# Fill matmuls in the waits of the first routing, and large SBUF buffers moved to multiples of 512 and 64 bytes, in a retention + routed experts + gated output kernel

## The chip, the cores and the metric

The kernel runs on one core of one Trainium2 chip. The time is the device time of one launch in microseconds (us). The engines are TensorE (PE in the rows, PEld its weight loads), VectorE (DVE), ScalarE (ACT), GpSimd (POOL) and SyncE (SP, which issues DMAs). They run side by side and meet at semaphores only.

## The reference, cut to what matters

```python
# 1 retention: 4 batches, 8 heads, 768 steps, head size 64
state = gamma * state + outer(k_t, v_t);  y_t = scale * q_t @ state
x = y as 3072 rows of 512
# 2 routing and experts: 8 experts, each takes exactly 384 tokens
logits = x @ w_gate
for idx in argsort(-logits.flatten()):          # highest first
    tok, e = idx // 8, idx % 8
    if assigned[tok] < 0 and counts[e] < 384: assigned[tok] = e; counts[e] += 1
out[mask_e] = relu(x[mask_e] @ w1[e]) @ w2[e]   # 512 -> 1024 -> 512
# 3 gated layer, 512 -> 1536 -> 512
result = (sigmoid(x @ w_gate2) * (x @ w_val)) @ w_out
```

## The kernel before

**Stages.** First the retention over 24 tiles of 128 tokens (`attend_*`); it leaves the rows `xrows` in DRAM and the `logits` in SBUF. Then eight rounds, one for each expert as it fills. A round gathers the expert's 384 rows, multiplies them through `w1`, `w2`, the gate and value layer and `w_out`, and scatters the result. Every product is made of three matmuls with values split into a high and a low part (`three`, L1420 to L1422, moving 384 columns of float32r; `out_products`, L1528 to L1530, 512 columns).

**Routing.** Which expert is full first is found by `visit(vis, i)` on TensorE and `route(vis, i)` on VectorE, in 11 steps that take turns: seven digit steps (`vis` 0 to 6), then `V_TIE` = 7, `V_COUNT` = 8, `V_RANK` = 9, `V_IDS` = 10. In a digit step VectorE compares keys with a ladder (`compare_first`, tile `above_first`, in two halves), TensorE adds up 24 products of 32x8 (L1357) into bank 7, VectorE tests the sums (`reached`) and takes their maximum (`flag_first`), TensorE adds the flags (L1365) and VectorE makes the next `prefix` from it. The routings of rounds 1 to 7 are woven into the matmuls of the round ahead. The routing of round 0 has nothing to be woven into: TensorE, VectorE and then GpSimd, which gathers the rows by their `ids` (three gathers, tile `xg`, each waits for nothing but `ids` and its turn), work one after another, and the matmuls of round 0 can't begin before.

**Around it.** Each engine takes its instructions in the order in which they are written; a waiting instruction holds all that stand behind it on its engine. On TensorE: `attend_tensor`, the 11 visits, `keep_busy(42)`, the transposes of the three gathered thirds (L1403, each waits for its gather), `first_tile_part` (which waits for `xl_ready`, made by ScalarE and VectorE from the transposes), then the rounds. `keep_busy(times)` issues so many matmuls of the table `segment` (192 columns, bfloat16) with `ones` as weights into bank 4, which nobody reads there; it waits for nothing itself.

**Addresses.** `sb` places buffers one behind another. In the built program `resident` begins at byte 28064 of a partition, which leaves 32 when divided by 64, and `ring`, `xh`, `xl`, `hh`, `hl`, `h2h`, `h2l` behind it leave 32 as well. The buffers of the retention are laid over them by `sa`: `qraw`, `kraw`, `vraw`, `dec`, `wr` and `pick` leave 32 too, and since `pick` is 32 bytes long, all from `lparts` on (`ks`, `qT`, `kT`, `att`, `state`, `xrow`, `xTa`) start at multiples of 64.

Of the kernel before, what the change touches and what calls it, by code (L numbers as in the profile page):

```python
# [4 lines left out]
F32 = mybir.dt.float32  # L5
# [8 lines left out]
P = 128  # L14


def retention_moe_glu_kernel(nc, q, k, v, w_router, w1, w2, w_gate, w_val, w_out, decay, out):
# [15 lines left out]
    with ctx:  # L33
        def sb(name, shape, dt):
            return ctx.enter_context(nc.sbuf_tensor(name, shape, dt))
# [24 lines left out]
        TABLES = 8 + 7 + 2  # L60

        RING = 8
        VECTOR_LEAD = 13
        FIRST_PIECES = 5
        STREAMED = KF + 2 * KD + RING
        OUT_STREAMED = STREAMED - KF - 2 * KD
# [6 lines left out]
        EVACUATED = KF + KD  # L73
        assert KF == RING and 2 * KD == RING and OUT_STREAMED <= KG and TT == 3 and RESIDENT % GROUPED == 0 and EARLY % GROUPED == 0

        V_TIE = DIGITS
# [3 lines left out]
        V_IDS = V_RANK + 1  # L80
# [21 lines left out]
        def us(t):  # L102
            return int(t * COLUMNS_PER_US)
# [8 lines left out]
        SPLIT_AFTER = us(5)  # L112
        split_at = {n: used_at[n - RING] + SPLIT_AFTER for n in range(RING, STREAMED)}
        split_at |= {n: max(used_at[n - RING], expert_at + us(1.5 * (n - STREAMED))) + SPLIT_AFTER
                     for n in range(STREAMED, STREAMED + RING)}
        assert list(split_at.values()) == sorted(split_at.values())
# [63 lines left out]
        above = sb("above", [P, U, RADIX], BF16)  # L180
        above_first = nc.alloc_sbuf_tensor_at("above_first", [P, U // FOLD, RADIX, FOLD], BF16, offset=at_above)

        at_big = nc.sbuf_base
        resident = sb("resident", [P, RESIDENT, 2, 512], F32R)
        at_ring = nc.sbuf_base
        ring = sb("ring", [P, RING, 2, 512], F32R)
        xh = sb("xh", [P, KD, CAP], F32R)
# [11 lines left out]
        def placed(name, shape, dt, offset):  # L199
            return nc.alloc_sbuf_tensor_at(name, shape, dt, offset=offset)  # L200
# [96 lines left out]
        if True:  # L297
            at_next = [shared]

            def sa(name, shape, dt=F32):  # L300

                t = placed(name, shape, dt, at_next[0])
                size = 4
                for n in shape[1:]:
                    size *= n
                at_next[0] += size
                assert at_next[0] <= at_end
                return t

            qraw = sa("qraw", [P, C, H, D])  # L310
            kraw = sa("kraw", [P, C, H, D])
            vraw = sa("vraw", [P, C, H, D])
            dec = sa("dec", [P, 2, C, H])
            wr = sa("wr", [P, KD, GROUP])
# [234 lines left out]
            def attend_vector(dve):  # L549
                nc.vector.memset(state[:, :, :, :], 0.0).then_inc(state_cleared, 1)  # L550
                for n in range(VECTOR_LEAD):
                    dve.sem_inc(lead, 1)
# [788 lines left out]
        def _(pe):  # L1341
# [4 lines left out]
            def visit(vis, i):  # L1346
                if vis < V_TIE:

                    first = isinstance(i, int) and i == 0
                    each = 1 if first else FOLD  # L1350
                    for t in range(0, U, each):
                        if t == 0:
                            pe.wait_ge(half_compared, i * DIGITS + vis + 1)
                        if t == U // 2:
                            pe.wait_ge(route_ready, i * (VISITS - 1) + vis + 1)
                        if first:
                            last = nc.tensor.matmul(PS_R[0:RADIX, 0:E], above_first[:, t // FOLD, :, t % FOLD], choice[:, :, t],  # L1357
                                                    start=t == 0, stop=t == U - 1)
                        else:
                            last = nc.tensor.matmul(PS_R[:, 0:FOLD * E], above[:, t:t + FOLD, :].rearrange("p t r -> p (t r)"),  # L1360
                                                    choice[:, :, t:t + FOLD], start=t == 0, stop=t == U - FOLD)
                    last.then_inc(route_done, 1)
                    if first:
                        pe.wait_ge(flagged, vis + 1)
                        nc.tensor.matmul(PS_K[:, 0:1], ones[0:RADIX, :], flag_first[0:RADIX, :], start=True, stop=True).then_inc(flags_added, 1)  # L1365
                    return
                if vis < V_IDS:
                    pe.wait_ge(route_ready, i * (VISITS - 1) + vis + 1)
                if vis == V_TIE:

                    nc.tensor.matmul(PS_R[:, 0:NF], below[:, :], tied[:, :, :].rearrange("p e u -> p (e u)"), start=True, stop=False)
                    nc.tensor.matmul(PS_R[:, 0:NF], ones[:, :], tied_before[:, :, :].rearrange("p e u -> p (e u)"), start=False, stop=True)
                    last = nc.tensor.matmul(PS_K[:, 0:E], ones[:, :], counted[:, :], start=True, stop=True)
                elif vis == V_COUNT:
                    last = nc.tensor.matmul(PS_K[:, 0:E], ones[:, :], counted_fresh[:, :], start=True, stop=True)
                elif vis == V_RANK:

                    nc.tensor.matmul(PS_K[:, 0:U], below[:, :], member[:, :], start=True, stop=False)
                    last = nc.tensor.matmul(PS_K[:, 0:U], ones[:, :], members_before[:, :], start=False, stop=True)
                else:  # L1380
                    pe.wait_ge(onehot_ready, 2 if i == 0 else 2 * (i + 2))
                    if isinstance(i, int) and i == 0:
                        for t in range(U):
                            if t == U // 2:
                                pe.wait_ge(onehot_ready, 4)
                            last = nc.tensor.matmul(PS_R[0:QUAD, 0:2 * BLOCKS], onehot[:, t, :],
                                                    slot_ids[:, t, :, :].rearrange("p n m -> p (n m)"), start=t == 0, stop=t == U - 1)
                    else:
                        for t in range(0, U, QUADS):
                            last = nc.tensor.matmul(PS_R[:, 0:QUADS * 2 * BLOCKS], onehot[:, t:t + QUADS, :].rearrange("p t c -> p (t c)"),  # L1390
                                                    slot_ids[:, t:t + QUADS, :, :].rearrange("p t n m -> p (t n m)"),
                                                    start=t == 0, stop=t == U - QUADS)
                last.then_inc(route_done, 1)

            def keep_busy(times):

                for n in range(times):
                    nc.tensor.matmul(PS_OUT[0][:, 0:NF], ones[:, :], segment[:, :, :].rearrange("p e u -> p (e u)"), start=True, stop=True)

            def transpose_third(j):  # L1400
                pe.wait_ge(third_gathered[j], 16)
                for a in range(KD):
                    last = nc.tensor.transpose(turned_third(j)[:, a, :], xg[:, j, a:DM:KD], ident[:, :])  # L1403
                last.then_inc(xt_done, 1)
# [19 lines left out]
            def one_round(i, follows):  # L1424
                vis, at = [0 if follows else VISITS], [0]

                def step(columns):

                    at[0] += columns
                    while vis[0] < VISITS and visit_at[vis[0]] <= at[0]:  # L1430
                        visit(vis[0], i + 1)
                        vis[0] += 1
# [112 lines left out]
                assert vis[0] == VISITS  # L1545
                out_products(KG - 1)

            for vis in range(VISITS):
                visit(vis, 0)
            keep_busy(42)  # L1550
            transpose_third(0)
            transpose_third(1)
            transpose_third(2)
# [39 lines left out]
```

## Time and profile before

| | us |
|---|---|
| median of 3 runs | 1074.34 (1073.55 to 1075.37) |
| the profiled execution, its own time | 1073.42 |
| its span, first to last instruction | 1071.4 |
| TensorE busy | 1031.9 (96% of the span) |
| VectorE busy | 694.8 (65%) |
| ScalarE busy | 326.7 (30%) |
| GpSimd busy | 121.3 (11%) |

The 2 us between the span and the time lie ahead of the first and behind the last instruction. The granted clock of TensorE, averaged over the span, is 0.981 of full speed; the two levels that it takes are 1.2 and 2.4 GHz (0.50 and 1.00 in the rows). A share of busy time is a mean over stages; what holds the end is told by the chain of waits and by the stretches below.

### The profile page before, as it was taken

How to read it: one execution, taken by the hardware profiler on the slowest of the kernel's cores; microseconds unless marked ns; L12 is line 12 of the kernel's file. 1: busy time of each engine (PE TensorE's matmuls, PEld its weight loads, DVE VectorE, ACT ScalarE, POOL GpSimd, SP SyncE). 2: the span in 40 equal slices, each digit the busy share in tenths (PEclk: the TensorE clock that was granted, in tenths of full speed). 3: DMA queues.
4: the chain of work that ended last, by engine and by line, in shares of the span. 5: the costliest groups of instructions: out<-in, count | busy, mean ns of one | idle time of the engine just before them, and what ended most of it. 6: DMA issues, size and time to landing. Idle time of an engine off the chain costs nothing.

```text
span 1071.4 us, 20371 instructions
## 1 busy us (share of the span) xinstructions
PE 1031.9 (96%) x7289; PEld 963.0 (90%) x7289; DVE 694.8 (65%) x1868; ACT 326.7 (30%) x621; POOL 121.3 (11%) x147
## 2 busy tenths in 40 slices
PE   8999839999999999999999999999999999999996
PEld 7888728989999999999999999999999999999995
DVE  4777768788677657765776577667765677554211
ACT  3222144412342324323332333223322341334110
POOL 3323301145100110010101010101001100110001
PEclk9999958999999999999999999999999999999998
DMA  9999775304330424132413232243214331424000
GB/s 193 215 214 225 171 207 158 108 16 136 77 111 18 128 67 127 34 93 76 138 50 90 79 120 69 61 106 109 80 45 123 90 99 40 126 72 118 1 1 29
DMA packets 197357, 107.71 MB, mean 101 GB/s; under 512 B 81936, under 2 KB 182800, under 8 KB 197264
## 3 DMA queue, kind: packets, MB, share of 16 engines
q1 hardware_dynamic: 193424, 93.94, 33.9%
q0 software_dynamic: 3840, 12.59, 3.8%
q8 instruction: 51, 0.84, 0.3%
q14 instruction: 42, 0.34, 0.1%
HBM read 88.41 MB, written 18.09 MB: 99 GB/s over the span
## 4 chain that ended last, share of the span: by engine, by line
PE 93%; DVE 3%; issue 1%; DMA 1%; SPq 1%; POOL 0%; ACT 0%; DVEq 0%; POOLq 0%; ACTq 0%
PE bank L1420 21%; PE bank L1422 21%; PE bank L1421 21%; PE bank L1529 6%; PE bank L1530 6%; PE bank L1528 6%; PE bank L669 2%; PE bank L739 2%; PE bank L735 2%; PE bank L695 1%; PE bank L702 1%; PE bank L749 1%; PE bank L716 1%; PE bank L1360 1%; PE bank L1357 1%
## 5 line engine op out<-in xcount | busy, mean ns | idle before, releaser
L1420 PE MATMUL bank<-h2h,resident 128*128 128x384 f32 x768 | 261.1, 340 | 0.0
L1422 PE MATMUL bank<-h2h,resident 128*128 128x384 f32 x768 | 257.8, 336 | 0.0
L1421 PE MATMUL bank<-h2l,resident 128*128 128x384 f32 x768 | 257.3, 335 | 0.0
L1420 PEld LDWEIGHTS bank<-h2h,resident 128*128 128x128 f32 x768 | 144.3, 188 | 2.9
L1421 PEld LDWEIGHTS bank<-h2l,resident 128*128 128x128 f32 x768 | 144.3, 188 | 2.9
L1422 PEld LDWEIGHTS bank<-h2h,resident 128*128 128x128 f32 x768 | 144.1, 188 | 0.0
L897 ACT ACTIVATE ring<-ring_raw 128x512 fp32r<-128x512 f32 x192 | 117.7, 624 | 51.6 <-DMA ring_raw<-in_moe_w_out_dram 43.1
L921 ACT ACTIVATE ph<-pf 128x384 fp32r<-128x384 f32 x96 | 50.4, 525 | 257.0 <-DVE pf L1228 257.0
L1237 DVE TENSOR_TENSOR ring<-ring_raw,ring 128x512 fp32r<-128x512 f32 x192 | 128.7, 695 | 0.0
L1228 DVE TENSOR_TENSOR pf<-bank,gate 128x384 f32<-128x384 f32 x96 | 53.4, 557 | 115.6 <-PE bank L1422 107.7
L1232 DVE TENSOR_TENSOR pl<-pf,ph 128x384 fp32r<-128x384 f32 x96 | 55.6, 579 | 56.8 <-ACT ph L921 56.8
L917 ACT ACTIVATE gate<-bank 128x384 f32<-128x384 f32 x96 | 46.9, 489 | 138.5 <-PE bank L1422 138.3
L1420 PE MATMUL bank<-xh,ring 128*128 128x384 f32 (+2 forms) x260 | 88.7, 341 | 0.3 <-DVE hl L1202 0.3
L1420 PE MATMUL bank<-hh,ring 128*128 128x384 f32 x256 | 87.0, 340 | 0.0
L1422 PE MATMUL bank<-xh,ring 128*128 128x384 f32 (+2 forms) x260 | 86.6, 333 | 0.0
L1421 PE MATMUL bank<-xl,ring 128*128 128x384 f32 (+2 forms) x260 | 86.6, 333 | 0.0
L1421 PE MATMUL bank<-hl,ring 128*128 128x384 f32 x256 | 85.7, 335 | 0.0
L1422 PE MATMUL bank<-hh,ring 128*128 128x384 f32 x256 | 85.7, 335 | 0.0
L1530 PE MATMUL bank<-ring,pl 128*128 128x512 f32 x192 | 76.0, 396 | 0.0
L1529 PE MATMUL bank<-ring,ph 128*128 128x512 f32 x192 | 75.8, 395 | 0.0
L851 POOL DMA_INDIRECT xg<-xrows,ids x24 | 23.7, 988 | 454.1 <-DVE ids L1185 417.3
L1528 PE MATMUL bank<-ring,ph 128*128 128x512 f32 x192 | 74.8, 390 | 0.2 <-issue 0.2
(197 smaller groups left out, 1653.1 us busy)
## 6 DMA issues: line engine op xcount, KB each, us to landing
ring_raw<-in_moe_w_dram SPq DMA_DIRECT2D x128, 256.0 KB, 3.1
ring_raw<-in_moe_w_out_dram SPq DMA_DIRECT2D x64, 256.0 KB, 3.0
qraw<-in_q_dram SPq DMA_DIRECT2D x24, 256.0 KB, 4.1
kraw<-in_k_dram SPq DMA_DIRECT2D x24, 256.0 KB, 4.7
vraw<-in_v_dram SPq DMA_DIRECT2D x24, 256.0 KB, 4.8
xrows<-xrow SPq DMA_DIRECT2D x96, 64.0 KB, 2.3
xlaid<-xg SPq DMA_DIRECT2D x7, 768.0 KB, 4.4
zg<-xlaid SPq DMA_DIRECT2D x28, 192.0 KB, 4.7
```

The costliest lines, as they stand in the source:

```text
L897: nc.scalar.activation(ring[:, n % RING, 0, :], ring_raw[n % RING][:, :], ACT.Copy).then_inc(piece_hi, 1)
L917: nc.scalar.activation(gate[:, f % 2, :], bank[2 * (f % 2)][:, 0:CAP], ACT.Sigmoid).then_inc(gate_ready, 1)
L921: nc.scalar.activation(ph[:, f % 2, :], pf[:, f % 2, :], ACT.Copy).then_inc(ph_ready, 1)
L1228: nc.vector.tensor_tensor(pf[:, f % 2, :], bank[2 * (f % 2) + 1][:, 0:CAP], gate[:, f % 2, :], ALU.mult).then_inc(p_ready, 1)
L1232: nc.vector.tensor_tensor(pl[:, f % 2, :], pf[:, f % 2, :], ph[:, f % 2, :].bitcast(F32), ALU.subtract).then_inc(pl_ready, 1)
L1237: nc.vector.tensor_tensor(ring[:, s, 1, :], ring_raw[s][:, :], ring[:, s, 0, :].bitcast(F32), ALU.subtract).then_inc(piece_lo, 1)
L1420: nc.tensor.matmul(ps, wh, xhi, start=start, stop=False)
L1421: nc.tensor.matmul(ps, wh, xlo, start=False, stop=False)
L1422: return nc.tensor.matmul(ps, wl, xhi, start=False, stop=stop)
L1528: nc.tensor.matmul(PS_OUT[j][:, :], ph[:, f % 2, toks], wh, start=f == 0, stop=False)
L1529: nc.tensor.matmul(PS_OUT[j][:, :], ph[:, f % 2, toks], wl, start=False, stop=False)
L1530: last = nc.tensor.matmul(PS_OUT[j][:, :], pl[:, f % 2, toks], wh, start=False, stop=False)
```

## The change

Two things. The first is in the addresses: a buffer `spare` is put in so that `resident` begins at a multiple of 512 (byte 28160 in place of 28064), and with it all large buffers move up by 96 bytes; all of them start at multiples of 512 or at least 64. In the retention `sa` rounds every start up to a multiple of 64, so that `qraw`, `kraw`, `vraw`, `dec`, `wr` and `pick` now leave no rest; the others keep theirs.

The second is on TensorE, in the first routing only: `keep_busy(36)` ahead of the visits, `keep_busy(4)` in each of the seven digit steps between the 24 products and the wait for `flagged`, `keep_busy(5)` behind steps 0 to 5, `keep_busy(18)` behind steps 6, 7, 8 and 9, and `keep_busy(50)` where 42 stood. That is 36 + 28 + 30 + 72 + 8 = 174 matmuls more, each with its weight load. No wait, no semaphore and no instruction of another engine changes.

```diff
+        LINE = 512
+        spare = -nc.sbuf_base % LINE
+        if spare:
+            sb("spare", [P, spare // 4], F32)
         at_big = nc.sbuf_base
+        assert at_big % LINE == 0
...
             def sa(name, shape, dt=F32):
+                at_next[0] += -at_next[0] % 64
                 t = placed(name, shape, dt, at_next[0])
...
                     last.then_inc(route_done, 1)
                     if first:
+                        keep_busy(4)
                         pe.wait_ge(flagged, vis + 1)
...
+            keep_busy(36)
             for vis in range(VISITS):
                 visit(vis, 0)
-            keep_busy(42)
+                if vis < V_TIE - 1:
+                    keep_busy(5)
+                elif vis < V_IDS:
+                    keep_busy(18)
+            keep_busy(50)
             transpose_third(0)
```

TensorE, the end of the retention and the first digit steps, before. `pick,lparts` is the last product of the retention, `choice,above_first` the 24 products of a digit step, `flag_first,ones` the sum of the flags.

```order
L684 MATMUL bank<-pick,lparts 128x8
L1357 MATMUL bank<-choice,above_first 32x8 x24
L1365 MATMUL bank<-flag_first,ones 128x1
L1357 MATMUL bank<-choice,above_first 32x8 x24
L1365 MATMUL bank<-flag_first,ones 128x1
```

The same place after; `segment,ones` are the fill matmuls.

```order
L690 MATMUL bank<-pick,lparts 128x8
L1405 MATMUL bank<-segment,ones 128x192 x36
L1363 MATMUL bank<-choice,above_first 32x8 x24
L1405 MATMUL bank<-segment,ones 128x192 x4
L1372 MATMUL bank<-flag_first,ones 128x1
L1405 MATMUL bank<-segment,ones 128x192 x5
L1363 MATMUL bank<-choice,above_first 32x8 x24
```

Every wait of the digit steps now has fill matmuls ahead of it on TensorE's queue; the products that count keep their order.

TensorE, from the step for ties to the transposes, before:

```order
L1371 MATMUL bank<-tied,below 128x192
L1372 MATMUL bank<-tied_before,ones 128x192
L1373 MATMUL bank<-counted,ones 128x8
L1375 MATMUL bank<-counted_fresh,ones 128x8
L1378 MATMUL bank<-member,below 128x24
L1379 MATMUL bank<-members_before,ones 128x24
L1386 MATMUL bank<-slot_ids,onehot 32x24 x24
L1398 MATMUL bank<-segment,ones 128x192 x42
L1403 MATMUL bank<-ident,xg 128x128 x12
```

and after:

```order
L1405 MATMUL bank<-segment,ones 128x192 x18
L1378 MATMUL bank<-tied,below 128x192
L1379 MATMUL bank<-tied_before,ones 128x192
L1380 MATMUL bank<-counted,ones 128x8
L1405 MATMUL bank<-segment,ones 128x192 x18
L1382 MATMUL bank<-counted_fresh,ones 128x8
L1405 MATMUL bank<-segment,ones 128x192 x18
L1385 MATMUL bank<-member,below 128x24
L1386 MATMUL bank<-members_before,ones 128x24
L1405 MATMUL bank<-segment,ones 128x192 x18
L1393 MATMUL bank<-slot_ids,onehot 32x24 x24
L1405 MATMUL bank<-segment,ones 128x192 x50
```

Four blocks of 18 stand in the four long waits, and the block ahead of the transposes has 50 in place of 42.

## Rows read from the trace of the kernel before

**Rows 1.** The page: TensorE's clock in 40 slices, and the chain by engine

```profile
PEclk9999958999999999999999999999999999999998
PE 93%; DVE 3%; issue 1%; DMA 1%; SPq 1%; POOL 0%; ACT 0%; DVEq 0%; POOLq 0%; ACTq 0%
```

**Rows 2.** Stretches: us, busy PE, PEld, DVE, ACT, POOL, PEclk, DMA share, GB/s

```profile
120.00:130.00 10.00, 7.90 (x131) 6.73 (x128) 6.66 (x14) 0.56 (x2) 1.32 (x2) 1.00 0.63 157
133.00:133.50 0.50, 0.00 (x0) 0.00 (x0) 0.47 (x3) 0.00 (x0) 0.00 (x0) 0.61 0.56 139
140.00:150.00 10.00, 4.99 (x113) 4.30 (x113) 5.61 (x27) 5.55 (x11) 0.00 (x0) 0.50 1.15 298
200.00:300.00 100.00, 99.83 (x567) 93.16 (x566) 75.66 (x187) 30.10 (x57) 34.54 (x27) 1.00 0.29 84
```

**Rows 3.** Timeline of TensorE, digit steps: start, us, line, [idle before <-releaser]

```profile
136.14 0.93 PE L1357 MATMUL bank<-choice,above_first 128*32 128x8 bf16 x24 [4.56 <-DVE above_first L995]
137.50 0.18 PE L1365 MATMUL bank<-flag_first,ones 32*128 32x1 bf16 x1 [0.43 <-DVE flag_first L1017]
138.35 0.96 PE L1357 MATMUL bank<-choice,above_first 128*32 128x8 bf16 x24 [0.67 <-DVE above_first L995]
139.75 0.18 PE L1365 MATMUL bank<-flag_first,ones 32*128 32x1 bf16 x1 [0.43 <-DVE flag_first L1017]
140.60 0.96 PE L1357 MATMUL bank<-choice,above_first 128*32 128x8 bf16 x24 [0.67 <-DVE above_first L995]
```

**Rows 4.** Timeline of TensorE, later steps, fill, transposes, first tile

```profile
153.40 0.34 PE L1371 MATMUL bank<-tied,below 128*128 128x192 bf16 x1 [2.24 <-DVE tied_before L1105]
...
156.04 0.19 PE L1375 MATMUL bank<-counted_fresh,ones 128*128 128x8 bf16 x1 [2.13 <-DVE counted_fresh L1115]
158.91 0.20 PE L1378 MATMUL bank<-member,below 128*128 128x24 bf16 x1 [2.68 <-DVE members_before L1132]
...
161.16 0.49 PE L1386 MATMUL bank<-slot_ids,onehot 128*32 128x24 bf16 x12 [2.02 <-DVE slot_ids L1157]
...
162.43 5.95 PE L1398 MATMUL bank<-segment,ones 128*128 128x192 bf16 x42
168.22 0.67 PE L1403 MATMUL bank<-ident,xg 128*128 128x128 f32 x4
...
170.81 0.75 PE L1403 MATMUL bank<-ident,xg 128*128 128x128 f32 x4 [0.68 <-DMA xg<-xrows,ids]
171.55 0.39 PE L1420 MATMUL bank<-xh,ring 128*128 128x256 f32 x1
```

**Rows 5.** VectorE's ids by the timeline, and the last gather by the chain

```profile
162.53 0.71 DVE L1185 TENSOR_REDUCE ids<-bank 32x3 uint32<-32x6 f32 x4 [0.59 <-PE bank L1386]
167.18 3.59 DMA xg<-xrows,ids
```

**Rows 6.** L1398 by stretch: us, busy PE, PEld, PEclk, DMA share, GB/s

```profile
167.00:167.20 0.20, 0.20 (x3) 0.18 (x2) 0.50 0.61 246
167.20:167.40 0.20, 0.20 (x5) 0.20 (x3) 0.89 0.41 164
```

**Rows 7.** Lines alone: ns min/median/max, window; L1371 in all rounds and in round 0

```profile
L1371 PE MATMUL bank<-tied,below x8: 257/258/340, 153.4 to 895.8; 128*128 128x192 bf16 x8
...
L1371 PE MATMUL bank<-tied,below x1: 340/340/340, 153.4 to 153.4; 128*128 128x192 bf16 x1
...
L1360 PE MATMUL bank<-choice,above x294: 176/177/191, 174.5 to 888.4; 128*128 128x32 bf16 x147
```

**Rows 8.** Timeline of TensorE in round 3: a digit step's six matmuls, and 384-column matmuls

```profile
639.83 0.33 PE L1420 MATMUL bank<-hh,ring 128*128 128x384 f32 x1
...
642.78 0.34 PE L1422 MATMUL bank<-hh,ring 128*128 128x384 f32 x1
642.96 0.32 PE L1360 MATMUL bank<-choice,above 128*128 128x32 bf16 x6
```

**Rows 9.** Weight loads of the retention: L735 (state, multiple of 64), L739 (vraw, rest 32)

```profile
L735 PEld LDWEIGHTS bank<-qT,state x320: 132/137/137, 20.1 to 128.7; 128*64 128x64 f32 x160
...
L739 PEld LDWEIGHTS bank<-att,vraw x384: 132/137/137, 15.1 to 128.9; 128*64 128x64 f32 x192
```

## The prediction, made before the changed kernel ran

> **What bounds the kernel now.** I read the page first: the chain that ended last is 93% TensorE, and TensorE's clock shows one dip, to 0.5 in the seventh of 40 slices [rows 1]. So two questions decide: how fast TensorE streams in the rounds, and what happens in the dip. The stretches answer the first: in the rounds TensorE is busy 99.8 of 100 us, at the full clock (2.4 GHz) [rows 2]. Nothing hidden there can be won by another engine; only TensorE's own rate could change it. They also show the dip: the clock fell within 133.0 to 133.5 us, stayed at 0.50 (1.2 GHz) through the digit steps, where TensorE is busy 4.99 of 10 us, and rose at about 167.2 us, 4.8 us into the 42 fill matmuls [rows 2, 4, 6].
>
> In the dip nobody is saturated. It is one chain of turns: a digit step repeats every 2.25 us (138.35 to 140.60), of which TensorE's 24 products hold 0.96 us and the flag sum 0.18 us; the rest is VectorE and handing over [rows 3]. The chain goes on through four later steps [rows 4], the `ids` at 162.53, three gathers one behind the other, and a last gather that takes 3.59 us from its issue at 167.18 [rows 5] and lands when the last transpose starts, at 170.81; the first tile starts at 171.55 and from there TensorE is dense [rows 4]. So the time follows the moment of `ids` one for one, and whatever doesn't move `ids` or the density behind 171.55 is worth nothing.
>
> **Part 1: the fill itself.** A fill matmul has 192 columns: 160 ns at 1.2 GHz, 80 ns at 2.4. The block of 42 bears that out: 4.8 us at the low level are 30 of them, the other 12 at 80 ns give 1.0, together 5.8 and the drain of the last, against 5.95 in the row [rows 4, 6]. At the high level the blocks fit their waits:
> - 36 x 80 ns = 2.9 us in a wait of 4.56 [rows 3].
> - In a digit step, 4 x 80 = 0.32 us between the last product and the flag sum. The products' last start is 0.96 - 0.18 = 0.78 us behind their first, 139.13, and the flag sum starts at 139.75: room 0.62 [rows 3].
> - 5 x 80 = 0.40 us between the flag sum's start and the next products: 140.60 - 139.75 = 0.85 room [rows 3].
> - 18 x 80 = 1.4 us in waits of 2.24, 2.13, 2.68 and 2.02 [rows 4].
> - 50 x 80 = 4.0 us in place of 5.95; the transposes then wait for their gathers alone. The first one may gain a few tenths, which is worth nothing since the third is last.
>
> So the fill costs nothing as long as the clock is high. It goes to bank 4, which VectorE doesn't read then, and no other queue is touched: 0 us. If the cover is gone (fill at 160 ns) it is priced as rival 1.
>
> **Part 2: what the higher clock gives.** Only TensorE's pieces of the chain shrink.
> - The 24 products. Now (0.96 - 0.18) / 23 = 34 ns from one to the next. No row shows this form at the high level. Bound on one side: the clock doesn't matter since the reads with strides hold it, 34 ns, gain 0. On the other: everything halves, 17 ns, gain 0.39 us a step. Nearest row: the same digit step in later rounds, whose moving operand reads `choice` with the same stride, at the high clock: six matmuls in 0.32 us with 0.177 for one [rows 7, 8], (0.32 - 0.177) / 5 = 29 ns. I take 29: 23 x 5 ns = 0.12 us a step, 0.8 us for seven.
> - The step for ties: two matmuls of 192 columns, 340 ns now against 258 at the high level [rows 7]; first matmul and the hand to the next, 2 x 0.08 = 0.16 us.
> - Lone small matmuls (flag sums, count, rank): they last 0.18 to 0.20 us now [rows 3, 4], and a small one in the rounds at the high clock 0.177 [rows 7]. So 0.01 to 0.02 each, ten of them: 0.15 us. The count's is hidden behind VectorE's own work anyway.
> - The last step's 24 products: (0.49 - 0.18) / 11 = 28 ns already at the low clock [rows 4]; gain at most 0.1 us, I take 0.05.
> Sum: 0.8 + 0.16 + 0.15 + 0.05 = 1.2 us earlier `ids`; with the bounds of the first item 0.35 to 3.1 us.
>
> For the 24 products the Trainium skill ("TensorE: Matmul & The Clock Gate", section "Wait — 56ns, not 53.3ns?") has a floor: start to start never falls below about 25 ns, however small the matmul. By it the gain would be an estimated 23 x 9 ns = 0.21 us a step, 1.45 for seven. The rows lie above that floor (28 and 29 ns) and agree with it; it would put the 17 ns bound out of reach.
>
> **Part 3: the addresses.** All big operands of the rounds go from a rest of 32 to multiples of 64. What TensorE does with such a rest in its weight loads can be read in the retention: loads of `state` (rest 0) and `vraw` (rest 32) have the same 137 ns [rows 9]. For the moving side at one column a cycle no row shows a multiple of 64, so that is rival 3. DMAs: in the rounds they hide behind TensorE (share 0.29 of the time [rows 2]); on the path stands only the last gather, 3.59 us [rows 5], most of it latency; a change of a few tenths either way is all I allow. I take 0.
>
> **The sum.** The profiled execution, 1073.42 with its span of 1071.4, becomes 1072.2; the median of the runs shown stands 0.92 above the profiled one, so 1074.34 - 1.2 = 1073.1 us. What can be told from no change is about 0.2%, 2.15 us: faster means below 1072.2, slower above 1076.5.
>
> **Rival 1: the clock doesn't hold in the digit steps, and the fill is what delays them (slower).** Before, TensorE was busy 79% of the stretch 120 to 130 and the clock held; it fell after the stretch behind it, in which TensorE was nearly idle; 50% busy did not bring it back [rows 2]. With the fill a step of about 2.1 us would hold 0.85 (products) + 0.32 + 0.18 + 0.40 us, that is 80%, which speaks for holding. Against it: 1.6 us stay empty between the 36 and the first products, and the products are tiny. If it falls, a fill costs 160 ns: 4 of them need 0.64 us of a room of 0.62, 5 need 0.80 of 0.85; with the hand-over about 0.12 us late each step, 0.8 us in seven; blocks of 18 need 2.9 us against 2.24 and 2.13, 1.4 us more. It decides from the point at which 9 fills (1.44 us) fill the room of 1.47. But a queue that is always full brings the clock up within about 5 us, as in [rows 4, 6], so the last two steps are spared. Together +2.2 us: 1076.5; with all seven steps 0.25 late and no recovery +4.
>
> **Rival 2: the clock falls behind the block of 50.** It ends at about 161.3 + 4.0 = 165.3, the first transpose can start at about 166.7, and until the last one three transposes of 0.7 us stand in 5 us. If the clock falls there, the first tile runs at 1.2 GHz until it rises again: 4.8 us at half speed [rows 4, 6] lose 2.4 us against the 1.2 gained: 1075.5. For it: before, the clock fell after about 1.5 us with nothing and little ahead of that [rows 2, 3]. Against: here dense work stands ahead.
>
> **Rival 3: the addresses speed TensorE's streams.** In a round a 384-column matmul follows the next in (642.78 - 639.83) / 17 = 173.5 ns [rows 8], while 384 columns at 2.4 GHz are 160. The code issues 8 x 480 - 12 = 3828 of them, and 864 of 512 columns. If the 13.5 ns are the price of the rest of 32: 52 us, and with the longer ones in proportion about 67: 1006 us. Against: a price of 8% is as well that of the form (float32r), and the weight loads don't feel the rest [rows 9].
>
> **Rival 4: the addresses help DMAs on the path.** The Trainium skill ("DMA: Bandwidth & Descriptors", section "How a descriptor splits into AXI transactions") says that a descriptor which doesn't start at a multiple of 256 bytes fetches bytes that it doesn't use. No row here shows the effect. As a mechanism of this kernel: the gather's 3.59 us and the loads ahead of the first retention tiles (TensorE is busy from the start only in part) could win 1 us together, with the 1.2 of the clock 1072.1.
>
> **How the numbers follow.** The clock holds and the steps shrink, nothing else: 0.70, time 1073.1, own range 1071.2 to 1074.2 by the bounds and the spread of runs. Rival 1: 0.12. Rival 2: 0.06. Rival 3: 0.06. Rival 4: 0.06. Range for 8 in 10: 1070.8 to 1076.0; left out are rival 3, the upper half of rival 1 and the tails. Faster: rival 3, half of rival 4, a sixth of the first case (17 to 22 ns products): 0.22. Slower: half of rival 1, a little of rival 2: 0.08. Same: 0.70.
>
> **What would show each step.** Granted clock 1.00 from 130 to 170; the digit step's period 2.25 falls to about 2.1, its 24 products from 0.96 to about 0.84 us; the step for ties 0.26 in its first matmul; `ids` about 1.2 us earlier, and the first 256-column matmul by as much; 173.5 ns between the matmuls of the rounds as before. Wrong would be: a clock of 0.50 with idle time of zero ahead of the flag sums (rival 1), 0.50 at the first tile (rival 2), another spacing in the rounds (rival 3), an unchanged `ids` at a high clock (34 ns held by the reads).

## The result, and the profile after

The changed kernel takes 1075.73 us (median of 22 runs, 1075.26 to 1077.27), the kernel before 1074.05 (22 runs, 1073.24 to 1075.37) on the same chips: ratio 1.0015, 95% interval 1.0010 to 1.0021. That is 1.7 us slower where 1.2 us faster was forecast. It lies inside the range and under the 0.2% that counted as a difference, but the sign is wrong, and the interval lies wholly above 1. The profiled execution took 1076.29 us.

The page of the kernel after: TensorE's clock in 40 slices (answers to [rows 1]), the main queue, and three loads of the retention with KB each and median us from issue to landing.

```profile
PEclk9999969999999999999999999999999999999998
...
q1 hardware_dynamic: 193424, 93.94, 31.7%
...
qraw<-in_q_dram SPq DMA_DIRECT2D x24, 256.0 KB, 3.5
kraw<-in_k_dram SPq DMA_DIRECT2D x24, 256.0 KB, 4.2
vraw<-in_v_dram SPq DMA_DIRECT2D x24, 256.0 KB, 4.3
```

The dip in the seventh slice is nearly as deep as before. The loads are shorter than they were; the same rows of the kernel before:

```profile
q1 hardware_dynamic: 193424, 93.94, 33.9%
...
qraw<-in_q_dram SPq DMA_DIRECT2D x24, 256.0 KB, 4.1
kraw<-in_k_dram SPq DMA_DIRECT2D x24, 256.0 KB, 4.7
vraw<-in_v_dram SPq DMA_DIRECT2D x24, 256.0 KB, 4.8
```

The timeline of TensorE after, first digit steps: L1363 are the 24 products, L1405 the fill, L1372 the flag sum (answers to [rows 3]).

```profile
130.61 3.13 PE L1405 MATMUL bank<-segment,ones 128*128 128x192 bf16 x36
135.24 0.96 PE L1363 MATMUL bank<-choice,above_first 128*32 128x8 bf16 x24 [1.50 <-DVE above_first L1001]
136.14 0.50 PE L1405 MATMUL bank<-segment,ones 128*128 128x192 bf16 x4
136.64 0.17 PE L1372 MATMUL bank<-flag_first,ones 32*128 32x1 bf16 x1
136.74 0.98 PE L1405 MATMUL bank<-segment,ones 128*128 128x192 bf16 x5
137.66 0.96 PE L1363 MATMUL bank<-choice,above_first 128*32 128x8 bf16 x24
138.55 0.82 PE L1405 MATMUL bank<-segment,ones 128*128 128x192 bf16 x4
139.30 0.18 PE L1372 MATMUL bank<-flag_first,ones 32*128 32x1 bf16 x1
139.42 0.98 PE L1405 MATMUL bank<-segment,ones 128*128 128x192 bf16 x5
140.33 0.96 PE L1363 MATMUL bank<-choice,above_first 128*32 128x8 bf16 x24
```

From the second step on no row has idle time ahead of it: VectorE's flag is there before TensorE gets to it. A step takes 140.33 - 137.66 = 2.67 us where it took 2.25 [rows 3]. The stretches of TensorE after: us, busy PE, granted clock, DMA share, GB/s (answer to [rows 2]).

```profile
136.00:136.50 0.50, 0.50 (x11) 1.00 1.12 328
136.50:137.00 0.50, 0.50 (x5) 0.72 1.13 338
137.00:138.00 1.00, 1.00 (x15) 0.50 1.04 264
140.00:150.00 10.00, 10.00 (x134) 0.50 1.03 306
150.00:156.00 6.00, 6.00 (x57) 0.50 0.41 153
156.50:157.00 0.50, 0.50 (x6) 0.50 0.00 0
157.00:158.00 1.00, 1.00 (x13) 0.90 0.00 0
...
174.50:177.50 3.00, 3.00 (x16) 0.50 0.38 109
```

The clock was still at its upper level when the first digit step began, fell between 136.5 and 137 us and stayed at 1.2 GHz until about 157, though TensorE was busy 100% of that time. It rose only about 4 us into the blocks of 18, which follow each other with nothing but the three products for ties between them. The timeline goes on (answers to [rows 4]):

```profile
152.78 3.06 PE L1405 MATMUL bank<-segment,ones 128*128 128x192 bf16 x18
155.64 0.37 PE L1378 MATMUL bank<-tied,below 128*128 128x192 bf16 x1
...
164.26 0.46 PE L1393 MATMUL bank<-slot_ids,onehot 128*32 128x24 bf16 x12 [0.37 <-DVE slot_ids L1163]
164.65 4.30 PE L1405 MATMUL bank<-segment,ones 128*128 128x192 bf16 x50
...
173.68 0.39 PE L1427 MATMUL bank<-xh,ring 128*128 128x256 f32 x1
...
178.24 0.42 PE L1427 MATMUL bank<-xh,ring 128*128 128x384 f32 x1
```

The starts of the same instructions cut every execution into stages. A row of this table is one profiled execution, in us: the start of the last product of the retention (`pick`), from it to the first digit products, on to the step for ties, to the last products of `ids`, to the first tile, to its first 384-column matmul, to the last matmul of the kernel, and the execution's time.

| kernel | pick at | to digits | to ties | to ids | to tile | to 384 | to last | time |
|---|---|---|---|---|---|---|---|---|
| before | 131.22 | 4.92 | 17.26 | 8.60 | 9.55 | 3.12 | 886.1 | 1073.42 |
| after | 130.40 | 4.84 | 20.40 | 8.62 | 9.42 | 4.56 | 885.4 | 1076.29 |

The difference of 2.87 us is -0.8 in the retention, -0.1, +3.14 in the digit steps, 0, -0.1, +1.4 in the first tile, which now runs at the low clock in large part, and -0.7 in the rounds. The spacing of the 384-column matmuls is unchanged: their groups have means of 340, 335 and 336 ns in both.

### The profile page after: what moved, and what is told of

It is laid out like the page before. It is cut to its first block, busy times and chain, and to the rows that moved or that the text cites. A ratio compares the mean times of both kernels' runs of the same rounds, so it can differ in the third digit from the quotient of the medians.

```text
span 1074.2 us, 20718 instructions
## 1 busy us (share of the span) xinstructions
PE 1051.7 (98%) x7463; PEld 979.6 (91%) x7463; DVE 696.0 (65%) x1868; ACT 326.8 (30%) x621; POOL 120.4 (11%) x147
## 4 chain that ended last, share of the span: by engine, by line
PE 95%; DVE 2%; SPq 1%; DMA 1%; issue 1%; POOL 0%; POOLq 0%; DVEq 0%
PE bank L1427 22%; PE bank L1429 21%; PE bank L1428 21%; PE bank L1536 6%; PE bank L1537 6%; PE bank L1535 6%; PE bank L675 2%; PE bank L745 2%; PE bank L741 2%; PE bank L1405 1%; PE bank L701 1%; PE bank L708 1%; SPq L392 1%; PE bank L755 1%; PE bank L722 1%; PE bank L1366 1%
```

## The experiments

Where no other time is named, a ratio is to the kernel before on the same chip, whose median was 1075.0 to 1075.1 in all three groups. A run without fill in the digit steps has the 42 of before ahead of the transposes, unless its diff says otherwise. Diffs are against the kernel after; those of `e5_between_transposes` and of `e7_line_64` to `e10_retention_32` are against `e1_addresses`. The kernel before had a median 1 us lower beside the kernel after (1074.05), so across groups the ratios are compared and not the times.

**First group: which half does what.** `e1_addresses` is the address part alone.

```diff
                     if first:
-                        keep_busy(4)
...
-            keep_busy(36)
...
-                if vis < V_TIE - 1:
-                    keep_busy(5)
-                elif vis < V_IDS:
-                    keep_busy(18)
-            keep_busy(50)
+            keep_busy(42)
```

> The addresses alone: the large buffers at multiples of 512 and 64 as in the changed kernel, no fill added (42 stay 42). My theory (the addresses help a little in the retention, where the changed kernel's last product ended at 130.76 in place of 131.58 us; all of the loss is the fill's): 1073.2 us, 0.8 below before, the gain inside the first 15 us, 173.5 ns between the 384-column matmuls as before. Rival A (the addresses do nothing, the 0.8 us is the chance of one execution): 1074.0. Rival B (the addresses cost, the fill is neutral): 1075.7.

Measured: 1072.88 us (11 runs), 0.9982 (0.9973 to 0.9990): 2 us faster.

`e2_fill` is the fill alone, with the old addresses.

```diff
-        LINE = 512
-        spare = -nc.sbuf_base % LINE
-        if spare:
-            sb("spare", [P, spare // 4], F32)
-        assert at_big % LINE == 0
...
-                at_next[0] += -at_next[0] % 64
```

> The fill alone, at the addresses of before. My theory (digit fills at the low clock, each step 2.67 in place of 2.25 us, and a first tile at the low clock in some executions): about 1076.5 us, 2.4 above before. Rival B (the addresses cost, the fill is neutral): 1074.1. In the profile: from the first digit product to the tie product 20.4 us in place of 17.3.

Measured: 1078.79 us (6 runs), 1.0038 (1.0026 to 1.0050). The halves have opposite signs, -0.18% and +0.38%; their sum, +0.20%, has the measured +0.15% within its intervals. That the change is nearly neutral is a coincidence of sizes. The fill alone cost 2.3 us more than I expected. Its profiled execution, the fastest of the six, has the 3.16 us of the digit steps and 1.4 in the first tile; what the others add isn't located.

`e3_no_digit_fill` leaves the fill out of the digit steps alone and keeps 36, the blocks of 18 and 50.

```diff
-                        keep_busy(4)
...
-                if vis < V_TIE - 1:
-                    keep_busy(5)
-                elif vis < V_IDS:
+                if V_TIE - 1 <= vis < V_IDS:
                     keep_busy(18)
```

> The changed kernel without its fill in the digit steps (the blocks of 4 and 5 are out; 36, four of 18 and 50 stay). My theory (the blocks of 4 and 5 at the low clock make the steps 0.42 us longer each): the step is back at 2.25 us, 2.5 us won, the first block of 18 still at the low clock and 0.6 to 0.8 us too long for its wait, perhaps the second too; 1074.0 to 1074.5 us. Rival (the loss comes from the clock falling at the first tile, behind the block of 50): 1075.5, as the changed kernel.

Measured: 1073.53 us (12 runs), 0.9993 (0.9983 to 1.0004). The digit steps are back at 2.25 us and last 17.82 us up to the ties. So of the 3.14 us lost there, 2.58 belong to the blocks of 4 and 5, and 0.56 to the block of 18 ahead of the ties, which takes 3.06 us at the low clock in a wait of 2.24.

`e4_longer_blocks` keeps everything and makes the block ahead of the digit steps and the one ahead of the transposes longer, so that they fill the waits there.

```diff
-            keep_busy(36)
+            keep_busy(54)
...
-            keep_busy(50)
+            keep_busy(68)
```

> The changed kernel with 54 fills in place of 36 ahead of the first digit step and 68 in place of 50 ahead of the transposes, so that neither empty stretch (1.5 us and 1.2 us in the changed kernel) is left. Theory A (it is the empty stretch ahead of the digits that lets the clock fall): the clock stays at 1.00 through the digits, the step takes 2.1 us, 1071.5 us. Theory B (the digit steps themselves, with their tiny products, are too little to hold the clock, full queue or not): the clock falls in the first or second step and stays down, step 2.67 us; the first tile at the full clock; 1075.0 us.

Measured: 1075.29 us (11 runs), 1.0002 (0.9994 to 1.0011). This run had what the prediction wanted, for two steps. Timeline of TensorE, and below it stretches of it (us, busy PE, clock, DMA share, GB/s):

```profile
135.72 0.96 PE L1363 MATMUL bank<-choice,above_first 128*32 128x8 bf16 x24
136.61 0.50 PE L1405 MATMUL bank<-segment,ones 128*128 128x192 bf16 x4
137.11 0.17 PE L1372 MATMUL bank<-flag_first,ones 32*128 32x1 bf16 x1
137.22 0.59 PE L1405 MATMUL bank<-segment,ones 128*128 128x192 bf16 x5
137.95 0.96 PE L1363 MATMUL bank<-choice,above_first 128*32 128x8 bf16 x24
...
140.19 0.96 PE L1363 MATMUL bank<-choice,above_first 128*32 128x8 bf16 x24
```

```profile
138.00:139.00 1.00, 1.00 (x26) 1.00 0.98 290
140.00:141.00 1.00, 0.85 (x25) 1.00 1.00 289
141.00:142.00 1.00, 1.00 (x11) 0.55 1.07 321
142.00:143.00 1.00, 1.00 (x10) 0.50 1.12 338
```

At the full clock the 24 products take 0.96 us, as at half of it, and the steps 2.23 and 2.24 us where they took 2.25. The full clock gives the digit steps nothing, and fill that runs at it costs them nothing. And it doesn't last: it fell at about 141 us, although TensorE was busy 0.85 to 1.00 of each us from 131 on. So the 1.50 us of idle time ahead of the digit steps, which this run doesn't have, isn't what makes the clock fall; without it the clock fell about 4 us later. Behind the block of 68 it held: from the first tile to its first 384-column matmul took 2.98 us. The step for ties met the full clock here too (155 to 156 us, granted clock 1.00):

```profile
155.15 0.25 PE L1378 MATMUL bank<-tied,below 128*128 128x192 bf16 x1
```

From there to the last products of `ids` it took 8.44 us, 0.16 less than before.

**Second group: less fill, and which addresses.** `e5_between_transposes` has the addresses, no fill ahead of `ids`, and fill around the transposes.

```diff
-            keep_busy(42)
+            keep_busy(50)
             transpose_third(0)
+            keep_busy(6)
             transpose_third(1)
+            keep_busy(6)
```

> The addresses, no fill in the visits, 50 fills in place of 42 ahead of the transposes and 6 more behind the first and the second transpose. Theory (the clock falls in some executions between the block and the first tile, where TensorE only has three transposes; that costs 1.3 us there, and fill in those waits keeps it up): the first tile always at 1.00, 3.1 us from its first matmul to the first of 384 columns, 0.3 to 0.6 us below the addresses alone: 1072.4. Rival (the block of 50, longer at the low clock, delays the transposes by as much as it saves): 1072.9, as the addresses alone.

Measured: 1072.91 us (11 runs), 0.9981 (0.9972 to 0.9990), the same as the addresses alone. In its profile the first tile ran at the full clock (3.11 us), but the median didn't move. The run can't tell whether the low clock there is rare or whether it costs too little.

`e6_short_digit_fill` halves the fill of the digit steps.

```diff
-                        keep_busy(4)
+                        keep_busy(2)
...
-                    keep_busy(5)
+                    keep_busy(3)
```

> The changed kernel with blocks of 2 and 3 in the digit steps in place of 4 and 5. Theory (a block costs only what it is longer than its wait at 1.2 GHz: 0.16 us for each matmul and 0.11 for each of two changes of weights; 2 need 0.54 of 0.62 us, 3 need 0.70 of 0.85): the step is back at 2.25 us although the clock is at 0.50, the same time as the changed kernel without digit fill, 1073.5. Rival (any fill in the digit step delays the product behind it, since its weights must be loaded afresh): step 2.35 to 2.5 us, 1074.5 to 1075.

Measured: 1073.97 us (11 runs), 0.9990 (0.9981 to 0.9999). Timeline of TensorE, third step:

```profile
139.12 0.50 PE L1405 MATMUL bank<-segment,ones 128*128 128x192 bf16 x2
139.62 0.18 PE L1372 MATMUL bank<-flag_first,ones 32*128 32x1 bf16 x1
139.73 0.66 PE L1405 MATMUL bank<-segment,ones 128*128 128x192 bf16 x3
140.47 0.96 PE L1363 MATMUL bank<-choice,above_first 128*32 128x8 bf16 x24
```

The shorter blocks fit into their waits at the low clock too, and the step is back at 2.25 us (17.83 us up to the ties, as in `e3_no_digit_fill`). The loss is a matter of length: fill that ends before its wait does costs nothing, and gains nothing.

`e7_line_64` is `e1_addresses` with the large buffers at a multiple of 64 bytes only (byte 28096).

```diff
-        LINE = 512
+        LINE = 64
```

> The addresses alone, but the large buffers at a multiple of 64 that is none of 256 or 512 (byte 28096). Theory A (what counts is the rest of 32 in 64, a DMA that writes SBUF in pieces of 64 bytes): as with 512, 1072.9, DMA share 0.92 from 20 to 120 us, a load of q lands 3.6 us after its issue. Theory B (pieces of 256 or 512 bytes count): DMA share about 1.0, q 4.1 us, 1074.5 to 1075 as before.

Measured: 1074.81 us (11 runs), 0.9999 (0.9990 to 1.0008): the gain is gone. The page of this kernel:

```profile
q1 hardware_dynamic: 193424, 93.94, 33.7%
...
qraw<-in_q_dram SPq DMA_DIRECT2D x24, 256.0 KB, 4.2
```

`e8_line_only` is `e1_addresses` with the 512 kept and the rounding to 64 inside the retention left out.

```diff
-                at_next[0] += -at_next[0] % 64
```

> The large buffers at multiples of 512 as in the changed kernel, but the retention's starts not rounded: qraw to pick have no rest, all from lparts on (ks, qT, kT, att, state, xrow, xTa) get a rest of 32, which they never had before. No fill. Theory (the addresses act on DMAs alone; of the DMAs only the stores of xrow see the rest): loads as fast as with the addresses alone, the xrow stores 2.3 in place of 2.1 us, the PE, DVE and ACT times of the retention the same to 1%; 1073.0 to 1073.5. Rival (TensorE or VectorE streams slower from a rest of 32): the retention longer by 1 us and more, with longer instructions, 1074.5 or above.

Measured: 1072.86 us (11 runs), 0.9981 (0.9972 to 0.9990), with the loads of `qraw`, `kraw` and `vraw` at 3.7, 4.2 and 4.3 us. The whole gain stands with the first half of the address part; the rounding to 64 bytes does nothing that can be measured.

**Third group: how fine, and where.** `e9_multiple_256` is `e1_addresses` with the large buffers at a multiple of 256 that is none of 512 (byte 28416).

```diff
-        spare = -nc.sbuf_base % LINE
+        spare = -nc.sbuf_base % LINE + LINE // 2
...
-        assert at_big % LINE == 0
+        assert at_big % LINE == LINE // 2
```

> The addresses alone, but the large buffers at odd multiples of 256 (byte 28416). Theory A (multiples of 256 count): as with 512: 1072.9, DMA share 0.92 from 20 to 120 us, a load of q 3.6 us. Theory B (512 counts): DMA share 1.0, q 4.1 us, 1074.5 to 1075.

Measured: 1072.75 us (11 runs), 0.9982 (0.9973 to 0.9991): 256 is enough. The median load of `qraw` took 3.9 us, that of `kraw` 4.3, the DMA share was 0.91.

`e10_retention_32` keeps the large buffers of the rounds at 512 and puts the buffers of the retention, `qraw`, `kraw` and `vraw` among them, 32 bytes beside it.

```diff
-            at_next = [shared]
+            at_next = [shared + 32]
...
-                at_next[0] += -at_next[0] % 64
```

> The large buffers at multiples of 512, but the retention's qraw, kraw, vraw, dec, wr and pick moved by 32 bytes, off every multiple of 64, and all behind them unrounded. Theory (the gain comes from the loads of q, k and v, which TensorE waits for at the start, and a little from the rest): DMA share back at 1.0, q 4.1 us, most of the gain gone, 1074.3. Rival (the gain comes from the rounds' own loads, the stores and the gather): 1073.0.

Measured: 1074.58 us (11 runs), 1.0001 (0.9991 to 1.0010), loads of 4.2, 4.8 and 4.9 us. With the large buffers of the rounds at 512 and only those of the retention off, nothing of the gain is left. So it is made in the retention, not in the rounds. Stretch 20 to 120 us: busy PE, PEld, DVE, ACT, POOL, clock, DMA share, GB/s, first of this kernel, then of `e1_addresses`:

```profile
20.00:120.00 100.00, 100.00 (x1604) 88.33 (x1606) 76.46 (x137) 25.90 (x62) 32.50 (x36) 1.00 1.01 215
```

```profile
20.00:120.00 100.00, 100.00 (x1608) 88.52 (x1602) 76.53 (x138) 25.40 (x62) 32.40 (x34) 1.00 0.92 217
```

The engines do the same work in the same time; only the share of the DMA engines differs, 1.01 against 0.92 at nearly the same GB/s. It is 0.99 to 1.01 in the four executions whose retention loads are off (before, `e2_fill`, `e7_line_64`, `e10_retention_32`), and 0.90 to 0.93 in the ten at 256 or 512. In this stretch the lower share wins no time: TensorE is busy 100.00 of 100 us in both.

`e11_digit_fill_only` has the addresses and of the fill only the blocks of 4 and 5.

```diff
-            keep_busy(36)
...
-                elif vis < V_IDS:
-                    keep_busy(18)
-            keep_busy(50)
+            keep_busy(42)
```

> The addresses, 42 fills as before ahead of the transposes, and of the other fill only the blocks of 4 and 5 in the digit steps. Theory (all of the fill's loss is these blocks at the low clock, and the loss adds up): steps of 2.67 us after the first, which runs as before; 6.5 x 0.42 = 2.7 us above the addresses alone: 1075.6. Rival (the loss needs the 36 and the 18 as well): 1073.5.

Measured: 1075.89 us (11 runs), 1.0012 (1.0001 to 1.0022). Against the addresses alone that is 3 us, with steps of 2.67 us: the blocks of 4 and 5 by themselves make nearly all of the fill's loss.

`e12_addresses_again` is `e1_addresses` once more, on another chip.

> The kernel with the addresses alone once more, on the same chip as the three others: 1072.9 again, 0.17 to 0.19% below before, if the first result was no chance of its chip.

Measured: 1072.75 us (11 runs), 0.9978 (0.9969 to 0.9987). The addresses alone are the fastest version, ahead of both kernels, on three chips (with `e8_line_only` and `e9_multiple_256`).

## Why the prediction was wrong, point by point

**Part 2, the gain of the clock: the term for the 24 products failed.** I took 29 ns a product at the full clock from the six matmuls of the later rounds and got 0.12 us a step. `e4_longer_blocks` had the full clock in two steps and 0.96 us in each, and so had the kernel after in its first: (0.96 - 0.18) / 23 = 34 ns at either level. The lower of my bounds was the truth: the clock doesn't set the pace of the products. That the reads with strides do, as the bound had it, no run shows. The nearest row misled: its matmuls have another form, 128 columns of weights and 32 moving ones. The prediction set against this bound the Trainium skill's floor of about 25 ns ("TensorE: Matmul & The Clock Gate", "Wait — 56ns, not 53.3ns?"); the products stay above it at either level. Of the small terms the step for ties was sized right and not reached: its two products still ran at 0.50 in the kernel after, and from ties to `ids` 8.60 us became 8.62; in `e4_longer_blocks` they ran at the full clock, and it was 8.44, the 0.16 that I had taken. The lone matmuls and the last step's products gave nothing that can be seen in the 8.62, although the clock was up from about 157 us.

**Part 1, the fill at no cost: it rested on the clock, and the clock didn't hold.** The prediction gave this a chance of 0.12, as rival 1. I counted busy time, 80% of a step (my terms add up to 1.75 of 2.1 us, which is 83%), as a reason for holding. TensorE was then busy 100% and had 0.50 for 20 us. The arithmetic of the blocks at the full clock was right: the two steps of `e4_longer_blocks` at that clock lost nothing.

**Rival 1 named the mechanism and the place, and mis-sized it twice.** It priced a step at 0.12 us late; measured are 0.42. A step after is the products' 0.78 us, nine fills of 160 ns, and four changes between unlike weights. The rows give the changes: the last product starts at 137.66 + 0.78 = 138.44 and the first fill at 138.55, that is 0.11 us; behind five fills of 0.80 us from 139.42 the products could start at 140.22, and start at 140.33. Together 0.78 + 1.44 + 4 x 0.11 = 2.66 us against 2.67 measured. Rival 1 had left the changes out. It also let the clock come back within 5 us of a full queue, as it had in the 42 fills of before [rows 4, 6]; here that took until 157 us, so all the steps paid (the first, in which the clock fell, 0.2 us). Its +1.4 for the blocks of 18 became 0.56, since the clock rose within the second such block.

**Rival 2, the first tile at the low clock, is in the profile (4.56 us in place of 3.12), and it isn't the fill alone.** From the first tile to the first 384-column matmul it took 4.0 to 4.6 us in six of the fourteen profiled executions: in all four with a block of 50 behind blocks of 18 (after, `e2_fill`, `e3_no_digit_fill`, `e6_short_digit_fill`), and in `e1_addresses` and `e9_multiple_256`, which have the 42 fills of before. In the other eight it took 3.0 to 3.2, `e12_addresses_again` among them, the same kernel as `e1_addresses`. In the six TensorE sat idle for 0.54 to 1.93 us between the block and the first transpose, because the block ended before the first gather had landed. In seven of the eight that idle time was 0 to 0.22 us, in `e4_longer_blocks` it was 0.55. So rival 2's mechanism fits: a block that runs at the full clock sooner ends sooner and leaves the gap. No run varied the gap by itself, so it isn't shown. The low clock costs less than I priced: 1.4 us, of which the rounds gave some back. They last 885.9 to 886.1 us where 12.6 to 12.8 us lie between `ids` and the first 384-column matmul, and 885.4 to 885.6 in every execution where over 13 do. So about 0.8 us are left, where rival 2 had 2.4.

**Part 3, the addresses at nothing: wrong by 2 us.** Rival 4 had the mechanism, a chance of 0.06, and half the size. The loads of `qraw`, `kraw` and `vraw` take 0.5 us less each, and a start at a multiple of 256 bytes decides. The rule quoted there from the Trainium skill ("DMA: Bandwidth & Descriptors", "How a descriptor splits into AXI transactions") has the same 256 bytes, and `e7_line_64` and `e9_multiple_256` agree with it. It speaks of what a transfer reads; here the sources didn't move and the destinations did, so the runs show it for the side that is written. My step that failed is "in the rounds they hide, on the path stands only the last gather": I had looked at the rounds and the digit steps and not at the retention, whose first tiles wait for these loads. Rival 4 did name them.

**Where those 2 us are saved is only half shown.** The end of the retention is one place: `pick` starts at 130.15 to 131.14 in the ten aligned executions with a profile (mean 130.66), and at 131.20 to 131.41 in the four others: 0.6 us. All of it is won in the first 20 us. There the first tiles wait for their loads; for `ks`, which GpSimd makes from the loaded `kraw`, TensorE waits 1.0 us in the kernel before and 0.3 in `e1_addresses`. From the first product with `state` to `pick` all fourteen take 111.1 us, at either share of the DMA engines. Timeline of TensorE before, then in `e1_addresses`:

```profile
20.09 0.44 PE L735 MATMUL bank<-qT,state 128*64 128x128 f32 x4
131.22 0.36 PE L684 MATMUL bank<-pick,lparts 128*128 128x8 f32 x2 [0.71 <-DVE logits L568]
```

```profile
19.69 0.44 PE L741 MATMUL bank<-qT,state 128*64 128x128 f32 x4
130.80 0.36 PE L690 MATMUL bank<-pick,lparts 128*128 128x8 f32 x2 [0.70 <-DVE logits L574]
```

A second place is likely and not shown. Between `pick` and the first digit products lie 4.8 to 5.0 us in ten of the executions, but 5.7 to 6.3 in `e7_line_64`, `e10_retention_32`, `e12_addresses_again` and `e5_between_transposes`. Timeline of VectorE and of GpSimd in `e12_addresses_again`, then of VectorE in `e1_addresses`:

```profile
133.24 1.12 DVE L1054 TENSOR_SCALAR key<-bits 128x24 int32<-128x24 int32 x1
```

```profile
132.99 1.33 POOL L292 TENSOR_TENSOR resident<-resident_raw,resident 128x512 fp32r<-128x512 f32 x1
```

```profile
132.83 0.18 DVE L1054 TENSOR_SCALAR key<-bits 128x24 int32<-128x24 int32 x1
```

In each of the four executions one such operation of VectorE, which takes 0.18 us elsewhere, takes 0.97 to 1.18 us beside GpSimd's conversion of `resident` and ends within 0.05 us of it. The conversions wait for a load of weights. The last one ahead of the digit steps starts at 131.2 us or later in the four executions with buffers off, and before that in eight of the ten aligned ones (126.2 to 131.1). On average the gap from `pick` to the digit products is 5.5 us in the four and 5.1 in the ten. That faster loads make it rarer for a conversion to get into the chain is likely, but with so few executions and such scatter it isn't shown, and I didn't vary it by itself. The rest of the 2 us isn't located. Part of it can't be seen at all, since the profiled execution of the kernel before (1073.42) is faster than its medians (1074.05 to 1075.14).

**Rival 3** (TensorE's streams) is out: the spacing of the rounds didn't move. That the result fell inside the range is luck, since mistakes cancelled: 2 us too little for the addresses and 4 too few for the fill, on a gain of 1.2 that wasn't there.

## What to carry to other kernels

Start the SBUF buffers that DMAs write at multiples of 256 bytes; here it took 96 bytes a partition. It pays where an engine waits for the load, as at the start of the retention. In the 100 us behind it the DMA engines' share fell and the time stayed. Before work is put in to keep TensorE's clock up, ask whether the matmuls on the chain run faster at the high clock at all, from a row of the very same form. Fill on a chain of turns must end within its wait at the low clock, changes of weights included; otherwise the first drop of the clock turns the cover into the bound.

## What the runs showed of the hardware

- TensorE at 100% busy for 20 us, from 137 to 157, with the granted clock at 0.50 throughout. In that time it ran the digit steps with their fill. The clock rose at about 157, 4 us into the blocks of 192-column fills.
- A bf16 product of 8 columns whose operands are read with strides followed the one before by 34 ns at 2.4 and at 1.2 GHz.
- A change between unlike weight shapes cost 0.11 us at the low clock, where like products follow each other by 0.034 us.
- The same 256 KB load (`qraw`) took 3.4 to 3.9 us with its destination at a multiple of 256 bytes and 4.1 to 4.2 otherwise, and the share of the DMA engines from 20 to 120 us was 0.90 to 0.93 against 0.99 to 1.01, at 212 to 220 GB/s in both.
- A small VectorE operation (TENSOR_SCALAR, 128x24) took 0.97 to 1.18 us in place of 0.18 while GpSimd converted a buffer of 128x512, and ended with it, in four executions.
